# Sinkhorn rounds spread over two chunks, second gate with the tokens stationary, both mixtures in one block

**Profile.** How to read it: one execution, slowest core, us unless ns; L and a number is a source line. 1 busy time by engine, 2 the same in 40 slices (tenths; PEclk the granted TensorE clock), 3 DMA queues, 4 the chain that set the end, 5 groups by cost and what they waited for, 6 DMA issues and landing times.

```text
span 2269.7 us, 31806 instructions
## 1 busy us (share of the span) xinstructions
PE 2104.9 (93%) x12371; PEld 1901.0 (84%) x12371; DVE 819.8 (36%) x1525; ACT 470.7 (21%) x662; POOL 406.3 (18%) x258
## 2 busy tenths in 40 slices
PE   6996333999989999999999999999999999999998
PEld 6995322999978998998898899899899899889888
DVE  6676776222253223223223223222322322322322
ACT  0112000344412122113112211211221221212211
POOL 4555112555510011002000100200020020003011
PEclk9998555999999999999999999999999999999999
DMA  6453100233310001001000100100010000000000
GB/s 138 79 83 100 51 0 10 79 131 131 122 56 0 0 12 44 0 0 56 0 0 0 55 0 0 55 0 0 0 55 0 0 31 25 0 0 14 17 24 28
DMA packets 105473, 79.33 MB, mean 35 GB/s; under 512 B 77408, under 2 KB 96992, under 8 KB 105440
## 3 DMA queue, kind: packets, MB, share of 16 engines
q1 hardware_dynamic: 102368, 69.44, 11.1%
q0 software_dynamic: 3072, 9.44, 1.2%
HBM read 69.43 MB, written 9.44 MB: 35 GB/s over the span
## 4 chain that ended last, share of the span: by engine, by line
PE 71%; DVE 1%; issue 0%; POOL 0%; DVEq 0%
PE bank L1000 71%; DVE weight L1332 0%; PE bank L972 0%; PE bank L1215 0%; DVE row_sum L1318 0%; DVE x_lo L993 0%; PE bank L984 0%; DVE weight L1321 0%; DVE col_part L1323 0%; POOL out_dram L1307 0%; DVE row_sum L1320 0%; DVE col_inv L1328 0%; DVE col_inv L1331 0%; DVE x_rows L1362 0%; DVE row_sum L1319 0%
## 5 line engine op out<-in xcount | busy, mean ns | idle before, releaser
L1000 PE MATMUL bank<-x_hi,w_hi 128*128 128x512 f32 (+1 forms) x1344 | 524.2, 390 | 1.9 <-ACT x_hi L1079 1.2
L1000 PE MATMUL bank<-x_hi,w_lo 128*128 128x512 f32 (+1 forms) x1344 | 523.8, 390 | 0.0
L1000 PE MATMUL bank<-x_lo,w_hi 128*128 128x512 f32 (+1 forms) x1344 | 520.4, 387 | 0.0
L1000 PE MATMUL bank<-w_hi,h_hi 128*128 128x384 f32 x1536 | 519.4, 338 | 0.0
L1000 PE MATMUL bank<-w_hi,h_lo 128*128 128x384 f32 x1536 | 518.8, 338 | 0.0
L1000 PE MATMUL bank<-w_lo,h_hi 128*128 128x384 f32 x1536 | 518.8, 338 | 0.0
L1279 ACT ACTIVATE h_hi<-bank 128x512 fp32r<-128x512 f32 x384 | 229.7, 598 | 1190.3 <-PE bank L1000 1190.3
L1338 DVE SCALAR_TENSOR_TENSOR h_lo<-bank,h_hi 128x512 fp32r<-128x512 f32 x384 | 265.6, 692 | 557.6 <-ACT h_hi L1279 557.6
L144 POOL TENSOR_TENSOR w_lo<-w_raw,w_hi 128x3072 fp32r<-128x3072 f32 x16 | 109.3, 6831 | 1310.6 <-ACT w_hi L136 1310.6
L1362 DVE SCALAR_TENSOR_TENSOR x_rows<-bank,weight,x_rows 128x384 f32 (+1 forms) x192 | 118.4, 618 | 530.2 <-PE bank L1000 530.2
L1000 PEld LDWEIGHTS bank<-x_hi,w_lo 128*128 128x128 f32 x1344 | 253.9, 189 | 53.5
(11 more groups left out here) (193 smaller groups left out, 1519.3 us busy)
## 6 DMA issues: line engine op xcount, KB each, us to landing
w_raw<-moe_w_dram SPq DMA_DIRECT2D x32, 1536.0 KB, 6.7
r_in<-r_dram SPq DMA_DIRECT2D x24, 192.0 KB, 3.2
k_in<-k_dram SPq DMA_DIRECT2D x24, 192.0 KB, 3.9
v_in<-v_dram SPq DMA_DIRECT2D x24, 192.0 KB, 4.1
x_dram<-x_rows SPq DMA_DIRECT2D x1, 4608.0 KB, 15.0
x_in<-x_dram,home POOLq DMA_INDIRECT x24
out_dram<-x_rows,home POOLq DMA_INDIRECT x24, 2.6
u_tok<-u_dram SPq DMA_DIRECT2D x1, 192.0 KB, 4.5
```

The source lines that it names most:

```text
L1000: done = nc.tensor.matmul(out_tile, a, b, start=first and n == 0, stop=last and n == len(terms) - 1, skip_group_check=True)
```

**Starting point.**

| | us |
|---|---|
| three runs | 2267.15, 2269.34, 2274.19 |
| median | 2269.34 |
| the profiled execution, its span from the first to the last instruction | 2269.7 |

**Computes.**

```python
x = attention(r, k, v, w, u)            # (3072, 384) rows of tokens
# first mixture: each token goes to one of E = 8 experts, 384 tokens each
for e in range(E):
    out[mask_e] = relu(x[mask_e] @ w1[e]) @ w2[e]
x = out
# second mixture: every token goes through every expert, with Sinkhorn weights
logits = x @ w_gate                     # (3072, 8)
P = exp(logits - logits.max())
for _ in range(8):
    P /= P.sum(1, keepdims=True) + 1e-9
    P /= P.sum(0, keepdims=True) + 1e-9
    P *= N / E
out = sum(P[:, e:e+1] * (relu(x @ w1[e]) @ w2[e]) for e in range(E))
```

**Change tried.**

1. The first mixture's block and the second's become one block. The loop over experts is written out in Python instead of a loop on the engine. x_in, the semaphores and the small Sinkhorn tiles move to the outer scope.
2. The second gate holds 128 tokens of x2T stationary and moves the 8 columns of gate2: three groups of tokens × three tiles d, nine matmuls in place of three, written as tokens × experts. ACT copies them straight to logits2. `turn_logits` and logitT2 are gone. The last expert's gate stands after hidden tile 0 of chunk 0.
3. The Sinkhorn rounds are cut into "rows", "parts" and "cols", placed by a table. Four column sums stand in chunk 0, four in chunk 1. The greatest logit is taken after hidden tile 1, the exponentials after tile 2.
4. Chunk 0's row tiles are copied unscaled to x_rows by ACT and scaled there by ACT (four instructions) when the weights are done, during chunk 1. DVE scales only from chunk 1 on, and for expert 0 it writes in place of adding. The memset of x_rows is gone. PE waits on one chunk of row tiles less.

The core of the diff:

```diff
-            def gate_products(pe, e):
-                pe.wait_ge(y_now, DT * e + DT)
-                for d in range(DT):
-                    last = nc.tensor.matmul(turn_ps[0:E, 0:CAP], gate2[:, d], x2T[:, d, bass.ds(CAP * e, CAP)],
-                                            start=(d == 0), stop=(d == DT - 1))
+                    def gate_products(e):
+                        pe.wait_ge(y_now, DT * e + DT)
+                        need(pe, logit2_kept, e)
+                        for j in range(CT):
+                            for d in range(DT):
+                                last = nc.tensor.matmul(logits2_ps[:, j * E:(j + 1) * E],
+                                                        x2T[:, d, CAP * e + j * P:CAP * e + (j + 1) * P], gate2[:, d],
+                                                        start=(d == 0), stop=(d == DT - 1), skip_group_check=True)
+                        last.then_inc(logit2_ready, 1)
...
+            COLUMN_SUMS = {("hidden", 0, 6): 0, ("out", 0, 7): 1, ("out", 0, 16): 2, ("out", 0, 25): 3,
+                           ("hidden", 1, 2): 4, ("hidden", 1, 5): 5, ("out", 1, 4): 6, ("out", 1, 14): 7}
+            STEPS = {(0, 3): ["rows0"], (0, 4): ["parts0"], (0, 6): ["cols0"], (0, 7): ["rows1"],
+                     (0, FT): ["parts1", "cols1", "rows2", "parts2", "cols2", "rows3", "parts3", "cols3", "chunk", "rows4", "parts4"],
+                     (1, 2): ["cols4"], (1, 3): ["rows5"], (1, 4): ["parts5"], (1, 5): ["cols5"], (1, 6): ["rows6"], (1, 7): ["parts6"],
+                     (1, FT): ["chunk", "cols6", "rows7", "parts7", "cols7"]}
...
+                    def body(i, g, after, e):            # PE
...
+                            if opening(i):
+                                if i == 0 and f == 0:
+                                    gate_products(E - 1)
+                                if ("hidden", i, f) in COLUMN_SUMS:
+                                    column_sums(COLUMN_SUMS["hidden", i, f])
+                        pe.wait_ge(w2_lo_done, E + e + 1)
+                        for j in range(QT):
+                            if opening(i) and i == 0:
+                                pe.wait_ge(y_now, DT * E)
+                                pe.wait_ge(logit2_kept, E)
+                            elif opening(i):
+                                pe.wait_ge(rows_copied, j + 1)
+                            else:
+                                need(pe, row_summed, QT * (i - 2) + j + 1)
...
+                        chunk_high(i + 1, after)         # ACT
+                        if opening(i) and i == 0:
+                            for j in range(QT):
+                                act.wait_ge(rows_ready, j + 1)
+                                nc.scalar.activation(sums[:, j], out_ps[j][:, 0:DM], ACT.Copy).then_inc(rows_copied, 1)
+                        if opening(i) and i == 1:
+                            act.wait_ge(weight_done, 1)
+                            act.wait_ge(rows_copied, QT)
+                            for j in range(QT):
+                                nc.scalar.activation(sums[:, j], sums[:, j], ACT.Copy, scale=weight[:, 0, j:j + 1]).then_inc(rows_weighted, 1)
...
+                    next_w1(E - 1)                       # POOL
+                    pool.wait_ge(top_ready, 1)
+                    nc.gpsimd.partition_all_reduce(top_all[:], top[:], P, bass.bass_isa.ReduceOp.max).then_inc(top_done, 1)
+                    next_w2(E - 1)
```

More of the change, by code:

```diff
@@ L956, in attention_moe_kernel @@
             top_neg = sb(late, "top_neg", [P, 1])
[L957 removed]
+            row_sum = sb(late, "row_sum", [P, T])
+            col_part = sb(late, "col_part", [P, E])
+            col_inv = sb(late, "col_inv", [P, E])
+            turn_ps = banks[7][:, 0:CAP]
+            logits2_ps = banks[7][:, CAP:CAP + CT * E]
             y_now = sem(late, "y_now")
             logit2_ready, logit2_kept = sem(late, "logit2_ready"), sem(late, "logit2_kept")
[L961 removed]
@@ L976, in keep_gate @@
[L976 to L985, removed]
@@ L988, in chunk_high @@
[L988 to L994, removed]
+            sums = x_rows
+            SINKHORNS = 8
+            COLUMN_SUMS = {("hidden", 0, 6): 0, ("out", 0, 7): 1, ("out", 0, 16): 2, ("out", 0, 25): 3,
+                           ("hidden", 1, 2): 4, ("hidden", 1, 5): 5, ("out", 1, 4): 6, ("out", 1, 14): 7}
@@ L996, in products, with early_sum, column_bank @@
+            def early_sum(n):
+                return any(k[0] == "hidden" and v == n for k, v in COLUMN_SUMS.items())
+            def column_bank(n):
+                return banks[7][:, P * QT - E:P * QT] if early_sum(n) else banks[0][:, 0:E]
             def products(out_tile, pairs, first, last):
@@ L1002, in products @@
                 return done
[L1004 to L1048, removed]
-                            for f in range(FT):
[L1050 to L1068, removed]
-                        for d in range(DT):
[L1071 to L1091, removed]
-                            else:
[L1094 to L1108, removed]
-                        def low_x(e, d):
-                            dve.wait_ge(x_hi_ready, DT * e + d + 1)
-                            nc.vector.tensor_tensor(x_lo[:, d, 0:CAP], turned_to(e, d)[:, 0:CAP], x_hi[:, d, 0:CAP].bitcast(F32), ALU.subtract)\
-                                .then_inc(x_lo_ready, 1)
-                        def expert(e, first, last_one):
-                            for f in range(FT):
-                                dve.wait_ge(h_hi_ready, FT * e + f + 1)
-                                nc.vector.scalar_tensor_tensor(h_lo[:, f, 0:CAP], hidden_ps[f % 4][:, 0:CAP], 0.0,
-                                                               h_hi[:, f, 0:CAP].bitcast(F32), ALU.max, ALU.subtract)\
-                                    .then_inc(h_lo_ready, 1)
-                            if not last_one:
-                                for d in range(DT):
-                                    low_x(e + 1, d)
-                            else:
-                                chunk_low(dve, 0, 0)
-                        for d in range(DT):
-                            low_x(0, d)
-                        experts(dve, expert)
-                    @block.gpsimd
-                    def _(pool):
-                        def rows_of(e):
-                            need(pool, x_turned, DT * e)
-                            for j in range(CT):
-                                nc.gpsimd.indirect_dma_start(
-                                    out=x_in[:, j], out_offset=None, in_=x_dram[:, :],
-                                    in_offset=bass.IndirectOffsetOnAxis(ap=home[:, CT * e + j:CT * e + j + 1], axis=0))\
-                                    .then_inc(x_loaded, 16)
-                        def next_w1(e):
-                            pool.wait_ge(hidden_ready, FT * (e + 1))
-                            w1_low(pool, e + 1)
-                        def next_w2(e):
-                            pool.wait_ge(h_used, FT * (e + 1))
-                            w2_low(pool, e + 1)
-                        pool.wait_ge(home_ready, 1)
-                        rows_of(0)
-                        rows_of(1)
-                        nc.gpsimd.memset(x_rows[:], 0.0).then_inc(rows_reset, 1)
-                        for e in range(E - 2):
-                            next_w1(e)
-                            rows_of(e + 2)
-                            next_w2(e)
-                        next_w1(E - 2)
-                        next_w2(E - 2)
-                        next_w1(E - 1)
-                        pool.wait_ge(rows_reset, 1)
@@ new lines, in chunks, with opening @@
+            def chunks(eng, head, body):
+                for g in range(2):
+                    body(g, g, g + 1, 0)
+                with eng.Fori(2, G - 1) as g:
+                    body(g, g, g + 1, 0)
+                body(G - 1, G - 1, 0, 0)
+                with eng.Fori(1, E) as e:
+                    head(e)
+                    with eng.Fori(0, G - 1) as g:
+                        body(e * G + g, g, g + 1, e)
+                    body(e * G + G - 1, G - 1, 0, e)
+            def opening(i):
+                return isinstance(i, int) and i < 2
```

436 lines of the change are left out of this document (262 added, 174 removed).

**Predicted.** PE's matmuls bound the kernel, with at most 22.6 us to win plus what the gates give. Chunk 0 -11.7, chunk 1 -1.4 and gates -1.4 made -14.5 us: 2254.8 us from the median, range 2249.5 to 2262.5.

**After the run.** The edit saved 0.56% of the run time.

| | kernel before | changed kernel |
|---|---|---|
| median of the runs | 2269.78 us (4 runs) | 2257.65 us (4 runs, 2256.65 to 2258.81) |
| ratio | | 0.9944, 95% interval 0.9932 to 0.9955 |
| profiled execution, span | 2269.7 us | 2255.7 us |

The change makes the kernel 12.1 us faster, with 14.5 forecast; the time lies inside the stated range. The ratio's interval, times 2269.78, is a gain of 10.2 to 15.4 us, so 14.5 is not outside what was measured. The same kernel measured a second time, beside the last experiments, took 2258.28 us, ratio 0.9942 (0.9928 to 0.9956). The two profiled executions differ by 14.0 us. The result also lists its own time for the changed kernel's profiled execution: 2257.41, 1.7 above its span. By the same 1.7 the profiled execution of before took 2271.4, more than three of its four times.

The account below looks back on a forecast made before the run.

Parts of the forecast that it names:

- The new wait: In chunk 0, PE waits 3.3 us for POOL's w2_low before the first output product; bounds 1.6 to 4.2.
- rival B: POOL takes up the all-reduce's code late, so the all-reduce starts 6.9 us later: 2261.8 us; chance 8%.
- The clock behind it: After PE's wait in chunk 0, 4.6 us at half rate, 2.1 us lost; bound nothing, or 2.6.
- The sum for chunk 0: Matmuls 33.45, gate 2.0, four column sums 0.9, wait 3.3, clock 2.1: 41.75 us against 53.4.
- DVE keeps up: DVE's rounds beside w2_low fit ahead of PE's column sums in chunk 0, the last by 0.4 us.
- The late sum 5: In chunk 1, DVE's parts5 ends 0.3 us behind hidden tile 5, so PE waits 0.3 us.
- The gates: First mixture: 18 loads take 2.0 us, each of seven gates wins 0.2, -1.4 us in all.
- The other 46 chunks and the end stay.: After chunk 1, nothing changes: PE never waits from 717.95 on, and a bank freed earlier wins nothing.
- The meeting of engines: Between the blocks, PE's wait of 1.6 us goes, with 21 turns and the low clock that follows.
- Rival E: The new gates' tiny matmuls lower the clock at each of eight gates, costing 25 us: 2280 us; chance 5%.
- The spread's theory of cause: In chunk 0, DVE's operations with two SBUF inputs don't run beside w2_low; one took 6.29 us instead of 0.36.

Follow-up runs that it names:

- two_blocks: The changed kernel with the two mixtures in two blocks again, all else kept; 2264.81 us, ratio 0.9973.
- before_own_max: The kernel before, with each partition's own greatest logit as the shift and no all-reduce on POOL; 2266.88 us, ratio 0.9983.

**Why the prediction was right, point by point.**

**The new wait.** Forecast 3.3 us with w2_low at 650.8, read 2.82 as idle time, or 2.98 as the forecast counts, from the step behind the last hidden matmul (646.56 + 0.24) to 649.78. The all-reduce and PE were both some 0.8 us ahead of the forecast. The code is taken up ahead of the wait for the greatest logit (at 623.3), so rival B did not happen. The estimate by the 6 us of the Trainium skill (GPSIMD Engine Reference, "Instruction dispatch") for a first call would have been 2.4; the trace lies between it and mine.

**The clock behind it.** This is the term that was mis-sized: I set 2.1 us for sure, by the 4.6 us at 0.50 that the earlier trace rows shows. It is a matter of the execution: 0 in one, 1.5 in another (1.73 more from expert 7 to chunk 1, 0.2 of it a longer wait), where the clock was low for 3.4 us. The sum for chunk 0 was 41.75 and the traces show 39.5 and 41.2.

**DVE keeps up.** Right at each sum, down to the 0.4 us of margin ahead of chunk 1. The late sum 5 is there: chunk 1 takes 34.70 against 34.65 by my sum (33.45 + 0.9 + 0.3), and moving the sum gives 0.3 back.

**The gates.** 0.2 us each forecast by the load of 0.11. The way from gate to gate is 28.64 us before and 28.41 after, so 0.23, seven times, 1.6 us. From the first transposes to the end of expert 7 the two traces differ by 1.05 only, since the clock rises 7.5 us behind the first transposes in the changed kernel and 6.3 in the one before, a matter of the execution. The 81 ns of the Trainium skill (TensorE: Matmul & The Clock Gate, "Back-to-back issue gap") would have made it 0.8 each; not here.

**"The other 46 chunks and the end stay."** The chunks did, to 0.01 us. The end did not. With the two blocks joined POOL's last drain takes 2.0 us more, and nothing hides it. This step failed.

**How close the sum is, and why.** Added up from the traces, against the kernel before, the parts give 1.05 (first mixture) + 13.97 (to chunk 1) + 1.33 (chunk 1) - 1.97 (end) = 14.38 us, next to 14.5. That is partly luck: the clock's 2.1 us stayed away, and the end cost 2.0 that were not in the sum. In the second execution, where the clock fell, the same parts give 12.9. The measured 12.1 has an interval that holds all of these.

**The meeting of engines.** I took 1.6 us, what the kernel before showed, as the price of a block's end. It was the price with w2_high after the meeting. With the changed order it is 4.4 and a low clock of 12 us. The steps work together: undone alone, the block costs 7 us and the spread 9, more than the whole change brings. What ACT's copies and the dropped turns are worth alone, no run separates.

**Rival E.** I gave it 5% and the real gate doesn't trigger it. Its mechanism is real: with 12 loads more it is there.

**The spread's theory of cause.** That w2_low locks DVE out was right and too narrow: a one-input operation is locked out too.

**What to carry to other kernels.**

When an engine's long instruction locks out another one's short ones, lay out both on one time line; give the short ones a place where nobody waits for them instead of making them faster. Before merging blocks, ask what each engine carries across the old border and what its last drain then has to wait for. And the all-reduce on POOL had an idle gap of 6.7 to 7.6 us behind it in every kernel here that has it, which a rewrite of the mathematics (here a shift per partition that the first normalization cancels) may make needless.

**What the runs showed of the hardware that I had not expected.**

- POOL's DRAIN took 2.03 us with 24 indirect transfers since the last one and 3.99 us with 48. Their number was not varied alone.
- A stretch of 18 fp32 loads with matmuls of 8 columns (2.10 us from the ordinary matmul before to the one behind) left TensorE at 2.4 GHz; 30 of them (3.44 us) were followed by 1.2 GHz at six of the first mixture's seven gates, 36 (4.11 us) at all seven, though PE counts as busy in all three.
- Waits of PE of 2.75 to 3.18 us were followed by the low clock four times in seven, and the two longest were among the other three; 4.2 and 6.8 us were followed by it in the one execution each.
- PE worked at the low clock for 11.9 us in two_blocks, where a gate of tiny matmuls lay in it. Beside chunks 0 and 1 of the kernel before and the changed one it lasted 3.4 or 6.8 us.
- A `tensor_scalar` of 24 columns on DVE took 3.61 us in place of 0.18 beside POOL's w2_low. A `tensor_reduce` of 192 columns took its usual 0.61 us beside it (before_own_max, 642.90).
